# Idle products on TensorE between the router and the first expert's chunk

## The chip, the cores and the metric

The kernel runs on one core of a Trainium2 chip. The metric is the device time of one execution in microseconds (us); lower is better. The core has four computing engines that run their own instruction streams and meet at semaphores: TensorE (PE, with its weight loads listed as PEld), VectorE (DVE), ScalarE (ACT) and GpSimd (POOL); SyncE (SP) issues most DMA transfers. The profile also records which share of its full clock TensorE was granted: 1.00 is 2.4 GHz, 0.50 is 1.2 GHz.

## What is computed

Three layers in a row. Clustered attention (2 batches, 8 heads, 768 tokens, 64 features; a query sees the keys of its own cluster), a mixture of 8 experts of which each token takes one, and a layer with a rational activation:

```python
x = attn_out.transpose(0, 2, 1, 3).reshape(B * S, H * D)        # 1536 x 512
expert_idx = np.argmax(logits, axis=1)                          # one of 8 experts
for e in range(E):
    mask = expert_idx == e
    h = np.maximum(x[mask] @ w1[e], 0.0)                        # 512 -> 1024
    out[mask] = gate_w[mask, None] * (h @ w2[e])                # 1024 -> 512
h = x @ w_in                                                    # 512 -> 2048
g = (a0 + a1 h + a2 h^2 + a3 h^3) / (1 + |b0||h| + |b1| h^2 + 1e-6)
return g @ w_out                                                # 2048 -> 512
```

## The kernel before

**Attention** runs head by head, six steps of 128 queries each, until about 299 us. XO holds the result, 12 tiles of 128 tokens, each token's row ending with its share of the router's logits, its gate and its number.

**Router and sort.** DVE picks each token's expert, TensorE counts the tokens with two small products (L473, L474, into PS), and DVE works out the row at which each token stands once they are sorted by expert (pos_i), a table of chunk bounds (table), and four pieces of the first expert's low weight halves. POOL then sends the 12 tiles of XO to xs_dram, each row to its sorted place, with 12 indirect DMAs (L869); each one adds 16 to rows_sent when it has landed.

**Experts.** The sorted tokens are worked on in chunks of 256. For the first chunk SP waits for rows_sent to reach 16 * NT (NT is 12), then loads xs from xs_dram (load_chunk, L274). ACT scales it by the gate into xg (L702, two instructions, semaphore xs_scaled). TensorE turns it around with eight 128x128 transposes (`transposes(0)`, L481) into the two PSUM banks of tx_bank; ACT rounds them into XH (L706), DVE takes the remainder into XL (L1137), and only then (xl_done) the products of the first expert may start. All matrix products are made from two halves per operand, so each is three products (L485 to L487 in cut_products). A chunk has four groups of 24 products of the first matrix (`hidden`, 128x256 each), then the next chunk's transposes, then 96 products of the second matrix. ACT takes each group's result out of PSUM as HH (L720), DVE the remainder as HL.

SP brings the weights of expert e + 2 when expert e is used up; POOL cuts out their high halves (L802), DVE the low halves (L998). Each engine executes its stream in the order in which it is written, so what is queued on TensorE behind a wait starts after it. TensorE reads the chunk bounds of each pair of experts from table into registers at the head of the loop over pairs (L503, L202); these instructions belong to its sequencer and move no data through the array.

**The last layer** runs over six chunks of 256 tokens, with w_in and w_out as weights. Its first products wait for the last expert's results, cut in two halves (L734, L1171).

**idle.** The kernel already has a helper `idle(n)` that issues n products of no use on TensorE: bf16, 128x512, junk with itself, into obank (PSUM bank 7, `PS[:, 7, :]`). It is used between the first steps of the prologue, at 1.5 to 17 us (L432). Between the router and the experts nothing of that kind stands.

The lines that the change touches are these, at the end of TensorE's router part:

```python
            pe.wait_ge(table_done, 1)

            pe.drain().then_inc(tx_done, 1)
            transposes(0)
            with pe.Fori(0, E // 2) as ep:
```

Of the kernel before, what the change touches and what calls it, by code (L numbers as in the profile page):

```python
# [18 lines left out]
NT = TOK // P  # L19
# [33 lines left out]
def program(nc, q, k, v, cent, emb, tau, w1, w2, w_in, w_out, coef_a, coef_b, cst, tokid, out, dbg=None):  # L53
# [4 lines left out]
    with ExitStack() as ctx:  # L58
# [3 lines left out]
        def sem(name):  # L62
            return ctx.enter_context(nc.semaphore(name))
# [112 lines left out]
        rows_sent, xs_in, tok_in = sem("rows_sent"), sem("xs_in"), sem("tok_in")  # L176
# [22 lines left out]
        def bounds(eng, e, rows=(0, 1, 2)):  # L199

            bottom, top = (0, 1, 0), (E + 5, E + 6, TOK)
            return [nc.values_load(table[0:1, r, bass.ds(e, 1)], engines=[eng.engine], min_val=bottom[r], max_val=top[r],  # L202
                                   skip_runtime_bounds_check_because=WHY) for r in rows]
# [113 lines left out]
        def _(pe):  # L317
# [111 lines left out]
            def idle(n):  # L429

                for _ in range(n):
                    nc.tensor.matmul(obank, junk[:, 0:P], junk[:, :], start=True, stop=True)  # L432
# [44 lines left out]
            def transposes(i):  # L477
                pe.wait_ge(xs_scaled, 2 * i + 2)
                for c in range(KD):
                    for r in range(2):  # L480
                        last = nc.tensor.transpose(tx_bank[:, c * CH + r * P:c * CH + (r + 1) * P], xg[:, r, c * P:(c + 1) * P], ident)  # L481
                last.then_inc(tx_done, 1)

            def cut_products(o, wh, wl, xh, xl, first, last):
                nc.tensor.matmul(o, wh, xh, start=first, stop=False)  # L485
                nc.tensor.matmul(o, wh, xl, start=False, stop=False)  # L486
                return nc.tensor.matmul(o, wl, xh, start=False, stop=last)  # L487

            def hidden(o, piece, par, xpar):

                for f in range(2):
                    for c in range(KD):
                        m = slice(c * CH + f * P, c * CH + (f + 1) * P)
                        last = cut_products(o[:, f * CH:(f + 1) * CH], HIGH[par][:, piece, m], LOW[par][:, piece, m],
                                            XH[xpar][:, c, :], XL[xpar][:, c, :], c == 0, c == KD - 1)
                return last
# [2 lines left out]
            pe.wait_ge(table_done, 1)  # L499

            pe.drain().then_inc(tx_done, 1)
            transposes(0)
            with pe.Fori(0, E // 2) as ep:  # L503
                limits = [bounds(pe, 2 * ep + par, (0, 1)) for par in range(2)]
                for par in range(2):
                    e = 2 * ep + par
                    lo, hi = limits[par]
                    with pe.Fori(lo, hi) as i:
                        pe.wait_ge(xl_done, i + 1)
                        for fp in range(4):  # L510
                            pe.wait_ge(w_low, 8 * e + fp + 1)
                            hidden(PS[:, fp, :], fp, par, 0).then_inc(h_ps, 1)
                        transposes(i + 1)
                        for dp in range(2):

                            pe.wait_ge((y_act, y_dve)[dp], i + 1)
                            for d in range(2):
                                for f in range(8):
                                    if dp == 0 and d == 0 and f % 2 == 0:
                                        pe.wait_ge(hl_done, 4 * i + f // 2 + 1)  # L520
                                        pe.wait_ge(w_low, 8 * e + 5 + f // 2)
                                    m = slice((f % 2) * DM + (2 * dp + d) * P, (f % 2) * DM + (2 * dp + d + 1) * P)
                                    last = cut_products(PS[:, 6 + dp, d * CH:(d + 1) * CH], HIGH[par][:, 4 + f // 2, m],
                                                        LOW[par][:, 4 + f // 2, m], HH[:, f, :], HL[:, f, :], f == 0, f == 7)
                            last.then_inc(y_ps, 1)
# [720 lines left out]
```

## Time and profile before

| | |
|---|---|
| median of 3 runs | 818.55 us (818.03 to 818.58) |
| the profiled execution, its own time | 820.48 us |
| its span, first to last instruction | 818.3 us |
| around the span | 2.2 us |
| PE busy | 751.3 us (92%) |
| PEld busy | 698.8 us (85%) |
| DVE busy | 608.4 us (74%) |
| ACT busy | 464.8 us (57%) |
| POOL busy | 355.0 us (43%) |
| mean granted clock of TensorE | 0.965 |

The page of the profile gives busy time per engine, the span in 40 slices of about 20 us, the chain of work that ended last, and the costliest groups of instructions. The trace behind it answers closer questions: every instruction with its start, duration and what released it; busy time and granted clock in any stretch. Durations of matmuls that overlap in the array include the overlap, so the pace of a stream of products is read from the distance of their starts. What the views gave for this case stands two sections further down, in numbered groups.

### The profile page before, as it was taken

The page shows a single profiled execution, that of the slowest core. Times are in us where ns is not written, and L with a number is a line of the kernel's source. Part 1 is how long each engine was busy: PE and PEld are TensorE (multiplying, and loading weights), DVE is VectorE, ACT ScalarE, POOL GpSimd, SP SyncE. Part 2 cuts the span into 40 slices and gives each one's busy share as a digit, 9 for nine tenths or more (in the row PEclk, how much of TensorE's full clock was granted, in tenths as well). Part 3 has the DMA queues.
Part 4 walks back from the last instruction along what each step waited for, and adds up shares of the span by engine and source line. Part 5 has one row for each costly group of instructions (what it writes and reads, how often), then busy time and mean ns, then how long its engine had stood idle before and what let it go on. Part 6 is the DMA issues. An engine that isn't in the chain of part 4 may idle for free.

```text
span 818.3 us, 15459 instructions
## 1 busy us (share of the span) xinstructions
PE 751.3 (92%) x5289; PEld 698.8 (85%) x5290; DVE 608.4 (74%) x976; ACT 464.8 (57%) x878; POOL 355.0 (43%) x334
## 2 busy tenths in 40 slices
PE   7899999999999840799999999979999999999996
PEld 4899899989999740699999999979989999999995
DVE  4788888888888863356765666799987877877773
ACT  4677877777877850211222121257776776677672
POOL 3666757766566108204554243552232321322232
PEclk9899999999999975699999999999999999999999
DMA  9311112111110037225666544450000000000000
GB/s 270 80 32 30 39 29 48 29 29 38 39 48 1 1 107 280 62 95 183 211 234 234 171 168 176 158 206 1 1 26 1 14 14 2 26 0 26 0 26 26
DMA packets 67907, 64.66 MB, mean 79 GB/s; under 512 B 30872, under 2 KB 53528, under 8 KB 67872
## 3 DMA queue, kind: packets, MB, share of 16 engines
q1 hardware_dynamic: 65024, 57.29, 21.8%
q0 software_dynamic: 1920, 6.70, 2.1%
q8 instruction: 19, 0.31, 0.1%
q10 hardware_dynamic: 928, 0.23, 0.1%
q14 instruction: 16, 0.13, 0.0%
HBM read 56.92 MB, written 7.29 MB: 78 GB/s over the span
## 4 chain that ended last, share of the span: by engine, by line
PE 49%; issue 24%; DVE 13%; POOL 8%; ACT 3%; DMA 1%; POOLq 0%; DVEq 0%; ACTq 0%
PE PS L485 8%; PE PS L486 8%; PE PS L487 8%; PE PS L397 6%; POOL HL L878 5%; PE PS L371 3%; PE PS L372 3%; PE PS L356 3%; PE PS L357 3%; PE PS L338 3%; DVE NM L930 2%; DVE PTL L1014 2%; POOL xs_dram L869 2%; POOL out L887 1%; PE PS L380 1%
## 5 line engine op out<-in xcount | busy, mean ns | idle before, releaser
L485 PE MATMUL PS<-XH,w_high 128*128 128x256 f32 x640 | 183.3, 286 | 7.6 <-DVE XL L1171 3.6
L486 PE MATMUL PS<-XL,w_high 128*128 128x256 f32 x640 | 183.0, 286 | 0.0
L487 PE MATMUL PS<-XH,w_low 128*128 128x256 f32 x640 | 182.9, 286 | 0.0
L802 POOL TENSOR_SCALAR w_high<-w_raw 128x1024 fp32r<-128x1024 f32 x80 | 101.7, 1293 | 132.3 <-DMA w_raw<-in_moe_w 104.7
L878 POOL TENSOR_TENSOR HL<-U,HH 128x512 fp32r<-128x512 f32 x48 | 62.6, 1305 | 184.4 <-ACT HH L741 184.4
L485 PEld LDWEIGHTS PS<-XH,w_high 128*128 128x128 f32 x640 | 124.6, 195 | 10.5 <-issue 8.8
L486 PEld LDWEIGHTS PS<-XL,w_high 128*128 128x128 f32 x640 | 124.7, 195 | 1.7
L487 PEld LDWEIGHTS PS<-XH,w_low 128*128 128x128 f32 x640 | 124.6, 195 | 0.0
L1014 DVE TENSOR_TENSOR PTL<-PS,PTH 128x384 fp32r<-128x384 f32 x192 | 98.0, 551 | 35.3 <-ACT PTH L637 35.1
L998 DVE TENSOR_TENSOR w_low<-w_raw,w_high 128x1024 fp32r<-128x1024 f32 x80 | 112.9, 1441 | 9.3 <-issue 9.2
L637 ACT ACTIVATE PTH<-PS 128x384 fp32r<-128x384 f32 x192 | 84.9, 490 | 46.2 <-PE PS L397 45.4
L930 DVE TENSOR_REDUCE NM<-PS 128x1 f32<-128x768 f32 x96 | 90.9, 947 | 3.2 <-PE PS L357 3.2
L397 PE MATMUL PS<-consts,PR 128*128 128x128 f32 x576 | 84.0, 281 | 8.3 <-DVE PTL L1014 4.5
L610 ACT ACTIVATE PR<-PS,NM 128x768 f32<-128x768 f32 x96 | 87.0, 906 | 4.4 <-DVE NM L930 4.4
L397 PEld LDWEIGHTS PS<-consts,PR 128*128 128x128 f32 x576 | 67.0, 145 | 17.6 <-DVE PTL L1014 7.7
L720 ACT ACTIVATE HH<-PS 128x512 fp32r<-128x512 f32 x32 | 19.2, 599 | 109.1 <-PE PS L487 109.1
L485 PE MATMUL PS<-w_high,HH 128*128 128x512 f32 x192 | 75.6, 394 | 4.1 <-POOL HL L878 2.5
L486 PE MATMUL PS<-w_low,HH 128*128 128x512 f32 x192 | 75.3, 392 | 0.0
L487 PE MATMUL PS<-w_high,HL 128*128 128x512 f32 x192 | 74.7, 389 | 0.0
L356 PE MATMUL PS<-B,A 128*128 128x512 f32 x192 | 73.9, 385 | 0.8 <-POOL A L843 0.8
L485 PE MATMUL PS<-HH,w_high 128*128 128x256 f32 x256 | 73.1, 285 | 0.0
L486 PE MATMUL PS<-HL,w_high 128*128 128x256 f32 x256 | 72.4, 283 | 0.0
(170 smaller groups left out, 1701.5 us busy)
## 6 DMA issues: line engine op xcount, KB each, us to landing
w_raw<-in_moe_w SPq DMA_DIRECT2D x64, 512.0 KB, 8.0
xs<-xs_dram SPq DMA_DIRECT2D x9, 578.0 KB, 8.1
w_raw<-in_moe_w_in SPq DMA_DIRECT2D x8, 512.0 KB, 8.1
w_raw<-in_moe_w_out SPq DMA_DIRECT2D x8, 512.0 KB, 8.1
QK<-in_q SPq DMA_DIRECT2D x16, 192.0 KB, 3.0
V<-in_v SPq DMA_DIRECT2D x16, 192.0 KB, 2.3
QK<-in_k SPq DMA_DIRECT2D x15, 192.0 KB, 3.2
xs_dram<-zeros SPq DMA_DIRECT2D x1, 578.0 KB, 3.3
```

Of the source, the lines that this page charges most:

```text
L356: nc.tensor.matmul(o[:, lo:hi], A1[par][:, cols], B1[par][:, lo:hi], start=True, stop=False)
L397: last = nc.tensor.transpose(pt_bank[hf][:, j * P:(j + 1) * P], PR[i % 2][:, c:c + P], ident)
L485: nc.tensor.matmul(o, wh, xh, start=first, stop=False)
L486: nc.tensor.matmul(o, wh, xl, start=False, stop=False)
L487: return nc.tensor.matmul(o, wl, xh, start=False, stop=last)
L610: nc.scalar.activation(PR[i % 2][:, :], s_bank(i % 2), ACT.Exp, bias=NM[:, par, i:i + 1], accum_out=SM[:, par, i:i + 1]).then_inc(exp_done, 1)
L637: nc.scalar.activation(PTH[grp][:, 3 * hf:3 * hf + 3, at:at + P], pt_bank[hf].rearrange("p (a q) -> p a q", a=3), ACT.Copy).then_inc(pth_d ...
L802: return nc.gpsimd.tensor_scalar(HIGH[par][:, p, :], RAW[par][:, p, :], 1.0, 0.0, ALU.mult, ALU.add)
L878: nc.gpsimd.tensor_tensor(HL[:, g:g + 2, :].rearrange("p a t -> p (a t)"), U[j % 2][:, :], HH[:, g:g + 2, :].rearrange("p a t -> p (a t)") ...
L930: nc.vector.tensor_reduce(NM[:, par, i:i + 1], s_bank(i % 2), AX.X, ALU.max, negate=True).then_inc(max_done, 1)
L998: nc.vector.tensor_tensor(LOW[par][:, p, :], RAW[par][:, p, :], HIGH[par][:, p, :].bitcast(F32), ALU.subtract).then_inc(w_low, 1)
L1014: nc.vector.tensor_tensor(PTL[i // GT][:, 3 * hf:3 * hf + 3, at:at + P], pt_bank[hf].rearrange("p (a q) -> p a q", a=3), PTH[i // GT][:, 3 ...
```

## The change

After the `drain` that frees the transpose banks, TensorE waits until all 12 scattered tiles have landed in xs_dram (the same count of rows_sent on which SP waits before it loads the first chunk), runs nine idle products, then the first chunk's transposes as before, and behind them five more idle products. The other engines' streams are unchanged.

```diff
             pe.wait_ge(table_done, 1)
 
             pe.drain().then_inc(tx_done, 1)
+            pe.wait_ge(rows_sent, 16 * NT)
+            idle(9)
             transposes(0)
+            idle(5)
             with pe.Fori(0, E // 2) as ep:
                 limits = [bounds(pe, 2 * ep + par, (0, 1)) for par in range(2)]
```

TensorE's stream between the router's last count and the reading of the table, in rows of instruction order; `[waits ...]` names the semaphores that the instruction waits for, junk is the operand of the idle products and xg the scaled first chunk:

```order
 L474 MATMUL PS<-OE,upper_b 128x96
-L481 MATMUL PS<-consts,xg 128x128 [waits table_done,xs_scaled]
+L432 MATMUL PS<-junk 128x512 [waits table_done,rows_sent]
+L432 MATMUL PS<-junk 128x512 x8
+L481 MATMUL PS<-consts,xg 128x128 [waits xs_scaled]
 L481 MATMUL PS<-consts,xg 128x128 x7
-L503 UNCONDITIONAL_BRANCH
-L503 ISA
+L432 MATMUL PS<-junk 128x512 x5
+L506 UNCONDITIONAL_BRANCH
+L506 ISA
 L202 TENSOR_LOAD table
```

The transposes keep their own wait for xs_scaled; nine products and one wait now stand ahead of them, and five products between them and the register work of the loop over experts. Line numbers behind this place are three higher in the changed kernel.

## Rows read from the trace of the kernel before

**Rows 1.** The page, first part and granted clock in 40 slices of 20.5 us
```profile
PE 751.3 (92%) x5289; PEld 698.8 (85%) x5290; DVE 608.4 (74%) x976; ACT 464.8 (57%) x878; POOL 355.0 (43%) x334
...
PEclk9899999999999975699999999999999999999999
```
**Rows 2.** Who TensorE waited for from 341 us on: total, times, longest
```profile
PE PS L485 <- DVE XL L1171: 3.6, 1, 3.6
PE PS L485 <- POOL HL L878: 2.5, 2, 2.3
PE PS L485 <- ACT OUT L748: 1.6, 1, 1.6
PE PS L485 <- issue: 1.5, 3, 0.5
```
**Rows 3.** Busy time and granted clock by stretch: us, engines, PEclk, DMA share, GB/s
```profile
291.00:293.20 2.20, 1.01 (x10) 0.86 (x8) 1.51 (x4) 1.72 (x6) 0.00 (x0) 1.00 0.00 0
293.20:296.64 3.44, 3.30 (x10) 3.33 (x11) 0.34 (x2) 0.00 (x0) 0.00 (x0) 0.50 0.00 0
296.64:300.04 3.40, 1.42 (x9) 0.96 (x8) 1.15 (x5) 2.45 (x4) 0.00 (x0) 1.00 0.00 0
300.04:341.01 40.97, 8.14 (x37) 7.53 (x38) 14.86 (x46) 4.45 (x7) 21.70 (x20) 0.50 0.62 219
341.01:535.57 194.56, 189.42 (x1579) 188.65 (x1578) 126.57 (x113) 42.78 (x65) 75.02 (x56) 1.00 0.51 178
535.57:538.99 3.42, 3.42 (x18) 3.42 (x18) 3.42 (x3) 0.00 (x0) 2.49 (x2) 0.50 0.74 247
```
**Rows 4.** The chain that ended last, 322 to 336 us: start, us, what
```profile
322.72 2.81 DMA xs_dram<-XO,pos_i
325.54 3.80 DMA xs<-xs_dram
329.37 1.35 ACT xg L702 x2
330.76 1.98 PE PS L481 x8
332.76 1.03 ACT XH L706
333.82 1.24 DVE XL L1137
335.18 0.58 PE PS L485
```
**Rows 5.** TensorE in order of time, first products of the first expert
```profile
335.18 0.58 PE L485 MATMUL PS<-XH,w_high 128*128 128x256 f32 x1 [2.46 <-DVE XL L1137]
335.56 0.41 PE L486 MATMUL PS<-XL,w_high 128*128 128x256 f32 x1
335.77 0.41 PE L487 MATMUL PS<-XH,w_low 128*128 128x256 f32 x1
335.98 0.41 PE L485 MATMUL PS<-XH,w_high 128*128 128x256 f32 x1
```
**Rows 6.** ACT takes out the groups of 24 products, in order of time
```profile
340.70 0.60 ACT L720 ACTIVATE HH<-PS 128x512 fp32r<-128x512 f32 x1 [6.92 <-PE PS L487]
343.78 0.60 ACT L720 ACTIVATE HH<-PS 128x512 fp32r<-128x512 f32 x1 [2.48 <-PE PS L487]
...
346.66 0.60 ACT L720 ACTIVATE HH<-PS 128x512 fp32r<-128x512 f32 x1 [1.05 <-PE PS L487]
349.54 0.60 ACT L720 ACTIVATE HH<-PS 128x512 fp32r<-128x512 f32 x1 [2.28 <-PE PS L487]
```
**Rows 7.** Stretches between the scatter's end and the first group's end, as Rows 3
```profile
325.60:330.76 5.16, 0.00 (x1) 0.01 (x1) 0.00 (x0) 1.34 (x2) 5.16 (x6) 0.50 0.48 116
...
335.18:341.00 5.82, 5.82 (x27) 5.82 (x28) 1.23 (x1) 0.30 (x1) 0.00 (x0) 0.50 0.01 3
```
**Rows 8.** TensorE in order of time in the prologue, with idle products (junk)
```profile
12.37 3.60 PE L432 MATMUL PS<-junk 128*128 128x512 bf16 x8
15.77 0.85 PE L343 MATMUL PS<-ident_b,OH 128*128 128x128 bf16 x6
16.41 1.20 PE L432 MATMUL PS<-junk 128*128 128x512 bf16 x4
```
**Rows 9.** A later fall and rise of the clock, columns as Rows 3
```profile
20.20:23.58 3.38, 2.46 (x24) 2.19 (x23) 1.69 (x3) 1.46 (x3) 0.95 (x2) 1.00 0.72 157
23.58:30.40 6.82, 6.64 (x29) 5.96 (x28) 4.74 (x9) 3.73 (x8) 6.42 (x6) 0.50 0.01 2
30.40:33.80 3.40, 2.39 (x21) 2.05 (x20) 3.11 (x6) 2.91 (x6) 2.92 (x5) 1.00 0.21 58
```
**Rows 10.** TensorE's sequencer: reads of the table and head of the loop
```profile
L202 PEldq TENSOR_LOAD <-table x4: 302/320/503, 331.0 to 332.6; - x4
...
L503 PEldq MOVE  x1: 29/29/29, 330.8 to 330.8; - x1
```
**Rows 11.** TensorE in order of time at the last layer's start
```profile
531.17 0.28 PE L487 MATMUL PS<-HH,w_low 128*128 128x256 f32 x1
535.08 0.35 PE L485 MATMUL PS<-XH,w_high 128*128 128x256 f32 x1 [3.63 <-DVE XL L1171]
```

## What the change will do to the time

> **What bounds the kernel now.** I read the page first: TensorE is busy 92% of the span, and its granted clock is full in nearly every slice but a few, the deepest dip lying in the slices around 290 to 345 us [rows 1]. So the question is how long TensorE runs at half clock while it has work on the path to the end. The table of stretches dates this. The clock is at 0.50 from 300.04 to 341.01 us, then at 1.00 for 194.56 us [rows 3]. The chain of work that ended last says what that half clock touches: the last scattered tile lands at 325.5, then come the load of the chunk (3.80), ACT's scaling (1.35), eight transposes (1.98), ACT's XH (1.03), DVE's XL (1.24), and the first expert product at 335.18 [rows 4]. The first expert then runs without a gap, 27 products in 5.82 us at clock 0.50 [rows 7]. Behind 341 us TensorE has only 9.2 us of waits in all, most of them at the last layer's start [rows 2]; it is the bound there, and weights are loaded when it has used up the ones before, so an earlier first expert should move everything behind it by the same amount.
>
> **What the half clock costs.** Products start 0.21 us apart at half clock (335.56, 335.77, 335.98) [rows 5]. At full clock a group of 24 takes 2.88 us, the distance of ACT's releases at 343.78, 346.66 and 349.54 [rows 6], or 0.120 us a product. The price is 0.213 - 0.120 = 0.093 us a product (0.213 is 0.42 over two between 335.56 and 335.98, with the next digit from 27 products in 5.82 us, whose first is slower). The 27 products cost 27 x 0.093 = 2.5 us more than at full clock. That is all the change can win there; full clock is not twice the pace, since the weight loads of 128 columns keep the distance at 0.120.
>
> **Part one, nine products ahead of the transposes.** They start when the last tile has landed, about 325.6. In the prologue, eight such products took 3.60 us from first start to last end, and four later ones 1.20 [rows 8]. Taking out one product's 0.6 us of pipeline, the slow pace is 3.0 / 7 = 0.43 us: nine take 9 x 0.43 + 0.2 = 4.1 us and end at 329.7. The transposes are released by ACT at 330.7 [rows 4]. So they lie inside the 5.16 us in which TensorE did nothing [rows 7], with 1.0 us to spare: cost zero. If ACT's xg came a microsecond earlier or the rows landed as much later for TensorE alone, what exceeds that would be added. The added wait holds back nobody: the `drain` that ACT waits for stands ahead of it, and what is queued behind it needs xs, which is loaded only after the same count.
>
> **Part two, five products behind the transposes.** The transposes end at 332.73 and the five take 5 x 0.43 = 2.15 us at half clock: 334.9. The first expert product is released at 335.1 by DVE [rows 4]. The spare is 0.2 us, and more if the clock rises on the way. They write to PSUM bank 7; ACT and DVE read banks 4 and 5 meanwhile. Nothing in the trace shows that pair side by side; by the steps' own durations (1.03 and 1.24) [rows 4] I take no effect, and 0.1 us of delay as the other bound. The register work at the head of the expert loop must not be late: its four table reads ran from 331.0 to 332.9 [rows 10], beside the transposes, and so should run beside the idle products.
>
> **When will the clock rise?** Rises stand in the trace after 3.3 to 5.8 us of dense work: work began at 293.3 and the clock rose at 296.64; at 535.08 with the rise at 538.99 [rows 3, 11]; at 335.18 with the rise at 341.01 [rows 3, 5]. In the changed kernel TensorE is dense from 325.6 to 329.7, pauses 1.0 us, and is dense again from 330.76 through the five products and, after at most 0.3 us, the expert. Counted from 330.76 the rise is due at 334.1 to 336.6; counted from 325.6, before that. I take a rise by 335.2, since the first stretch has to count for something and the profiled execution before is the slowest rise of the three. Then the gain is 2.5 us. If the nine products alone bring the rise, the transposes too run fast, and with eight of them in about 1.1 us instead of 1.98 it is 3.4. If the unprofiled runs before rose after 3.3 rather than 5.8 us, there was only 3.3 x (0.093 / 0.213) = 1.4 us to win.
>
> The Trainium skill (TensorE: Matmul & The Clock Gate, Part 4: PE-mode transpose) speaks against this: it says that the full clock does not engage for transposes because they do not count as TensorE activity in the same way. The nearest rows here lean the same way without proving it: between 23.58 and 30.40 TensorE was busy 6.64 of 6.82 us with transposes and small products among others, and the clock stayed at 0.50 [rows 9]. If so, the dense stretch starts with the five products at 332.7.
>
> **The sum.** Nine products 0, wait 0, five products 0, first expert -2.5: the profiled execution would go from 820.48 to 818.0, and the median from 818.55 to 816.05. I say 816.0. The profiled execution is 1.9 us longer than the median, so some runs may have had less half clock to give back; the range keeps that.
>
> **Rivals.**
> *Partial.* The transposes or the pause don't count and the rise comes 3.3 to 5.8 us after 332.7, at 336.0 to 338.5. Saved is the stretch to 341.0, 2.5 to 5.0 us, of which 0.093 / 0.213 = 0.44 is time: 1.1 to 2.2 us, about 817.1. For it: the 6.82 us at half clock [rows 9]. Against: bf16 transposes and idle products alone ran on either side of the prologue's change of pace [rows 8].
> *Given back later.* At the last layer's start TensorE pauses from 531.4 to 535.08 [rows 11]; the clock falls at 535.57 and rises at 538.99 [rows 3], so 3.42 us of products run at half clock. If the new timing lets it fall during the pause and rise as late as in the first expert (5.8 us after the first product), it costs 2.4 x 0.44 = 1.0 us more, leaving 1.5: 817.1. It may as well fall better for us.
> *Nothing.* The clock rises when it did: 818.5. For it there is only that idle products with the same operand twice have not been seen here to bring a rise by themselves.
> *Slower.* The sequencer takes up the loop's register work only after the five products have gone through: 1.9 us for the table reads [rows 10] plus 0.5 us around them behind 334.9 gives a first product at 337.3, 2.1 us late; in that new pause the clock goes down or stays down, and the first expert pays the 5.8 us of half clock as before. 818.55 + 2.1 = 820.65. It decides from the point where reads queue behind matmuls rather than beside them; the reads beside the transposes [rows 10] speak against it.
>
> **How the numbers follow.** Full gain 0.67 (time 815.1 to 817.0, 816.0 likeliest), partial 0.14, given back later 0.07, nothing 0.08, slower 0.04. The range reaches from 814.9 (gain 3.4 and a little of the spread of the runs) to 818.0, which takes in full, partial and given-back cases and leaves out nothing and slower. A measurement of this kernel can tell about 0.2% (1.6 us) from no change. Faster by more needs under 816.9: nearly all of the full case and a third of the partial one, 0.69. Within 0.2%: the rest of these and the nothing case, 0.27. Slower by more: 0.04.
>
> **What would show each step.** Nine products start near 325.6 and end before 330.7, the transposes still released by ACT. The five end before XL does, and the first expert product is still released by DVE at 335.2 (at 334.3 if the transposes ran fast). The granted clock is 1.00 when it starts, and the first four of ACT's releases stand 2.88 us apart from the first on. The waits behind 341 us stay near 9.2 us. Wrong would be: a rise behind 336, a first product behind 335.4, or a longer stretch at 0.50 near 533.

## The result

The changed kernel took 816.42 us (median of 19 runs, 812.96 to 818.25) against 819.78 us for the kernel before (19 runs, 817.72 to 821.4): a ratio of 0.9961 with a 95% interval of 0.9953 to 0.997, that is 3.2 us faster (2.5 to 3.9). The forecast was a gain of 2.5 us, and 816.0 us. The profiled execution took 816.42 us, its span 814.3.

TensorE in order of time in the profile after (start, duration, operands, count; in brackets the idle time before and what ended it), to be read against [rows 4, 5]:

```profile
324.49 3.62 PE L432 MATMUL PS<-junk 128*128 128x512 bf16 x8 [24.84 <-DMA xs_dram<-XO,pos_i]
329.43 1.97 PE L481 MATMUL PS<-consts,xg 128*128 128x128 f32 x8 [1.32 <-ACT xg L705]
331.19 1.83 PE L432 MATMUL PS<-junk 128*128 128x512 bf16 x5
333.85 0.38 PE L485 MATMUL PS<-XH,w_high 128*128 128x256 f32 x1 [0.83 <-DVE XL L1140]
334.07 0.28 PE L486 MATMUL PS<-XL,w_high 128*128 128x256 f32 x1
334.19 0.28 PE L487 MATMUL PS<-XH,w_low 128*128 128x256 f32 x1
```

Nine products run before the transposes (the record of one is missing, eight stand there) and end 1.3 us before ACT releases these. Five run behind, and end 0.83 us before DVE's XL releases the first expert product. That one is released as before by DVE, but its successors start 0.12 us apart instead of 0.21 [rows 5]. The stretches of the same profile (length, busy time of PE, PEld, DVE, ACT, POOL, granted clock, DMA share, GB/s), to be read against [rows 3, 7]:

```profile
298.23:324.49 26.26, 0.34 (x3) 0.27 (x5) 12.60 (x45) 1.78 (x3) 15.90 (x15) 0.50 0.80 295
...
329.43:331.40 1.97, 1.97 (x9) 1.85 (x10) 0.00 (x0) 0.00 (x0) 0.86 (x1) 0.50 0.35 69
331.40:332.36 0.96, 0.96 (x3) 0.30 (x2) 0.00 (x0) 0.93 (x1) 0.00 (x0) 0.50 0.98 381
332.36:333.85 1.49, 0.66 (x3) 0.10 (x2) 1.22 (x1) 0.10 (x1) 0.00 (x0) 1.00 0.17 66
333.85:339.67 5.82, 5.82 (x48) 5.82 (x49) 3.05 (x3) 0.60 (x1) 0.00 (x0) 1.00 0.01 3
339.67:530.33 190.66, 186.37 (x1554) 185.57 (x1552) 122.75 (x110) 42.46 (x64) 74.24 (x56) 1.00 0.52 179
530.33:537.16 6.83, 6.00 (x28) 6.03 (x29) 6.81 (x5) 0.50 (x2) 3.92 (x3) 0.50 0.95 337
```

The clock rises at 332.36, while the five products run and 1.5 us ahead of the first expert product. In its first 5.82 us the expert starts 48 products, where it was 27 [rows 7]. ACT takes its first four groups at 337.02, 339.90, 342.78 and 345.66, 2.88 us apart from the first on. TensorE's waits behind 335 us are 7.9 us in all, where 9.2 stood behind 341 [rows 2]; the difference is in one wait for POOL's HL, 1.0 instead of 2.3. Further down the clock is low for 6.83 us instead of 3.42 [rows 3]; more on that below.

**Where the time went, by stretches.** Executions differ by some microseconds for reasons that lie ahead of the change: the first scatter of rows starts anywhere from 303.5 to 307.7 us in the fourteen traces of this study. So the traces are compared between marks: from the transposes' start to the first expert product, from there to the last layer's first product, and from there to the end of the span (us, worked out from the starts in each trace).

| kernel | idle products ahead of / behind the transposes | clock rises, us from the first expert product | transposes to first expert product | to the last layer | to the end |
|---|---|---|---|---|---|
| before | none | 5.8 after it | 4.42 | 199.90 | 283.2 |
| base16 | none | 5.0 after it | 4.42 | 199.35 | 283.2 |
| wait_only | none | 5.2 after it | 4.39 | 199.40 | 282.6 |
| nine_only | 9 / 0 | 5.7 after it | 4.43 | 199.59 | 282.5 |
| after | 9 / 5 | 1.5 ahead of it | 4.42 | 197.31 | 283.1 |
| both16 | 9 / 5 | 0.7 ahead | 4.43 | 197.10 | 283.2 |
| five_only | 0 / 5 | 0.4 ahead | 4.42 | 197.12 | 282.8 |
| five_again | 0 / 5 | 1.5 after it | 4.42 | 197.86 | 283.6 |
| three_behind | 0 / 3 | 1.4 ahead | 4.42 | 197.20 | 283.8 |
| twelve_five | 12 / 5 | 3.4 ahead | 3.60 | 197.23 | 282.3 |
| warm_all | 80 / 10 | 21.3 ahead | 3.55 | 197.22 | 282.3 |
| warm_ahead | 80 / 0 | fell 0.9 ahead, rose 5.9 after | 3.55 | 199.73 | 282.6 |
| late_idle | 9 / 5 | 1.2 ahead | 4.42 | 197.21 | 282.4 |
| twenty_behind | 9 / 20 | 3.6 ahead | 6.40 | 197.38 | 282.5 |

The profiled pair differs by 4.0 us of span: 1.6 us lies ahead of the first scatter (306.75 against 305.16) and has nothing to do with the change; 0.3 us of that is lost again on the way to the first product; 2.59 us lies in the experts; 0.1 us behind. The last column is the span less the start of the last layer's first product; for before that is 818.3 - 535.08. The kernels other than before and after are described in the next section.

### The profile page after: what moved, and what is told of

The parts are those of the page before. It is cut to its first block, busy times and chain, and to the rows that moved or that the text cites. A ratio compares the mean times of both kernels' runs of the same rounds, so it can differ in the third digit from the quotient of the medians.

```text
span 814.3 us, 15486 instructions
## 1 busy us (share of the span) xinstructions
PE 751.4 (92%) x5302; PEld 696.2 (86%) x5304; DVE 607.3 (75%) x976; ACT 464.4 (57%) x878; POOL 354.9 (44%) x334
## 4 chain that ended last, share of the span: by engine, by line
PE 49%; issue 24%; DVE 13%; POOL 8%; ACT 3%; DMA 1%; POOLq 0%; DVEq 0%; ACTq 0%
PE PS L485 8%; PE PS L487 8%; PE PS L486 8%; PE PS L397 6%; POOL HL L881 5%; PE PS L371 3%; PE PS L372 3%; PE PS L356 3%; PE PS L357 3%; PE PS L338 3%; DVE NM L933 2%; DVE PTL L1017 2%; POOL xs_dram L872 2%; POOL out L890 1%; PE PS L380 1%
```

## Experiments

Each kernel of this section holds the table of chunk bounds as 16-bit numbers, where the kernels before and after have 32-bit ones. The first pair tests this edit by itself.

### base16 and both16: the two kernels with the edit that all experiments share

```diff
-        table = sb("table", [1, 3, E], I32)
+        table = sb("table", [1, 3, E], mybir.dt.uint16)
```

> The kernel before with one edit: the table of chunk bounds is held as 16-bit numbers instead of 32-bit ones, which all later experiments share. No theory gives this a cost: the four reads of the table on TensorE took 0.3 to 0.5 us each beside the transposes. Expected: a ratio of 1.000 to the kernel before (within 0.001), the clock at 0.50 from about 300 us until 3 to 6 us after the first expert product.

> The changed kernel (nine idle products after the rows have landed, five behind the transposes) with the 16-bit table. Theory (clock): the first expert starts at full clock, ratio 0.996 to 0.997 to the kernel before (2.5 to 3.3 us), clock 1.00 at the first expert product. Rival (the gain lies in the code's place or in the table's reads, not in the clock): the ratio moves away from 0.996 by more than 0.001 with this edit.

Measured: base16 0.9996 (0.9984 to 1.0007), both16 0.9956 (0.9941 to 0.9971). No effect of the edit can be told from zero, and the gain of the change does not hang on the table's form.

### wait_only, nine_only, five_only: the parts alone

```diff
             pe.drain().then_inc(tx_done, 1)
+            pe.wait_ge(rows_sent, 16 * NT)    # wait_only, nine_only
+            idle(9)                           # nine_only
             transposes(0)
+            idle(5)                           # five_only
```

> Only TensorE's wait for the landed rows is added; no idle products. 16-bit table as in base16. Theory (clock): nothing changes, ratio 1.000 within 0.001, clock still 0.50 at the first expert product and for 3 to 6 us behind it. Rival (the wait's place alone moves the sequencer's work or the transposes): the ratio is at or below 0.997.

> The wait and the nine products ahead of the transposes, without the five behind them. 16-bit table. Theory (the whole stretch from the transposes on must be dense): TensorE stands still for about 2.4 us between the transposes and the first expert product, so the clock rises only after it in most executions: gain 0 to 1 us, ratio 0.999 to 1.000. Rival (nine products alone bring full clock and it lasts over the gap): the same gain as with both, ratio 0.996, and the clock at 1.00 before the transposes end.

> Only the five products behind the transposes; no wait and no nine. 16-bit table. Theory (transposes count as dense work): transposes and five products are 4.1 us of dense work ahead of the first expert product, the clock rises at 334 to 336.6, within 1.5 us of it: gain 1.9 to 2.6 us, ratio 0.997 to 0.998. Rival (transposes don't count, the nine are what brings the clock up): the dense work starts with the five at 332.7, the rise comes at 336 to 338.5: gain about 1 us, ratio 0.999.

Measured on one chip: wait_only 1.0001 (0.9989 to 1.0013), nine_only 0.9991 (0.998 to 1.0002), five_only 0.9964 (0.995 to 0.9979). The wait costs and brings nothing that can be told from zero, and neither do the nine alone. The five alone bring what the two together do, within the noise. nine_only's stretches, from the nine's start on, columns as above:

```profile
326.53:330.55 4.02, 4.02 (x9) 1.18 (x9) 0.00 (x0) 0.13 (x1) 4.02 (x5) 0.50 0.66 149
331.82:336.24 4.42, 1.97 (x8) 1.57 (x9) 1.23 (x1) 1.02 (x1) 0.97 (x1) 0.50 0.43 136
336.24:341.90 5.66, 5.66 (x26) 5.66 (x27) 1.23 (x1) 0.13 (x1) 0.00 (x0) 0.50 0.01 3
```

The nine end at 330.55 with the clock still at 0.50. TensorE works 1.97 of the next 4.42 us, and the first expert product starts into the same half clock as in the kernel before: 5.66 us of it. In five_only the dense stretch begins with the transposes:

```profile
327.65:331.70 4.05, 4.05 (x13) 2.30 (x13) 0.99 (x1) 1.02 (x1) 1.00 (x1) 0.50 0.47 148
331.71:332.07 0.36, 0.04 (x2) 0.01 (x1) 0.22 (x1) 0.00 (x0) 0.00 (x0) 1.00 0.00 0
332.07:337.90 5.83, 5.83 (x48) 5.83 (x49) 3.05 (x3) 0.60 (x1) 0.00 (x0) 1.00 0.01 3
```

Eight transposes and five idle products, 4.05 us without a gap, and the clock is at 1.00 when the expert begins. The rival held that the transposes don't count; then the dense work would have begun with the five at 329.4, and a rise 2.3 us later would be quicker than any the kernel before shows (3.3 to 5.8). The measured gain, 3.0 us (1.7 to 4.1), lies above the rival's 1 us as well; the theory had said 1.9 to 2.6.

### warm_all and warm_ahead: full clock before the chunk arrives

```diff
             pe.drain().then_inc(tx_done, 1)
+            idle(60)
             pe.wait_ge(rows_sent, 16 * NT)
-            idle(9)
+            idle(20)
             transposes(0)
-            idle(5)
+            idle(10)                          # warm_all; nothing in warm_ahead
```

> Idle products through the whole scatter: 60 ahead of the wait for the landed rows, 20 between it and the transposes, 10 behind them. 16-bit table. Theory (clock): the clock is 1.00 from the middle of the scatter on, the transposes take 0.9 to 1.1 us instead of 1.97, and the first expert product comes 0.9 us earlier and at full clock: gain 3.3 to 3.6 us in every execution, ratio 0.9955 to 0.996, a little better than with nine and five (0.9956 and 0.9961). Rival (the idle products cost the scatter or the chunk's load something): the stretch from the first scatter to the chunk's landing, 22.6 us before, grows by the amount that is lost.

> As warm_all, without the ten products behind the transposes: 60 and 20 ahead of them, then a pause of about 2.5 us before the first expert product. 16-bit table. Theory (products ahead work if they bring full clock, and the nine fail since they stop before that): the clock is at 1.00 from the scatter's middle and, as at the last layer's start, falls only around or after the first expert product: gain between 0.9 us (it falls there) and 3.3 us (it stays), ratio 0.996 to 0.999. Rival (only what stands behind the transposes counts): ratio 0.999, gain 0.9 us from the faster transposes alone.

Measured: warm_all 0.9955 (0.9939 to 0.9972), warm_ahead 0.9986 (0.9973 to 0.9998). In both the clock is up from about 313 us and the transposes take 1.09 us instead of 1.97:

```profile
325.46 4.49 PE L432 MATMUL PS<-junk 128*128 128x512 bf16 x20 [1.25 <-DMA xs_dram<-XO,pos_i]
330.80 1.09 PE L481 MATMUL PS<-consts,xg 128*128 128x128 f32 x8 [0.85 <-ACT xg L706]
331.73 2.32 PE L432 MATMUL PS<-junk 128*128 128x512 bf16 x10
334.35 0.38 PE L485 MATMUL PS<-XH,w_high 128*128 128x256 f32 x1 [0.30 <-DVE XL L1141]
```

That was warm_all. From first scatter to the first chunk's issue it took 18.82 us, as in base16: the idle products cost the scatter nothing. warm_ahead, same columns as the stretches above, is without the ten:

```profile
312.60:330.51 17.91, 15.66 (x72) 6.78 (x71) 0.81 (x1) 1.34 (x2) 15.40 (x17) 1.00 0.62 216
330.51:333.10 2.59, 1.09 (x8) 0.85 (x8) 0.41 (x1) 1.02 (x1) 0.89 (x1) 1.00 0.51 148
333.10:334.05 0.95, 0.00 (x0) 0.00 (x1) 0.82 (x1) 0.00 (x0) 0.00 (x0) 0.50 0.60 228
334.05:339.90 5.85, 5.85 (x27) 5.85 (x28) 1.23 (x1) 0.32 (x1) 0.00 (x0) 0.50 0.00 0
```

After 18 us at full clock, TensorE works 1.09 us on the transposes and then stands; 1.5 us into that pause the clock falls, and the expert pays the whole 5.85 us again. In this trace the transposes' end and the fall are at 331.60 and 333.11, and all that is left is the faster transposes (3.55 instead of 4.42 us to the first product); the ratio agrees, 1.1 us (0.2 to 2.2). So this rival was right: what stands between the transposes and the expert decides. Being at full clock before does not carry over the 2.5 us.

### three_behind and twenty_behind: how many

```diff
             transposes(0)
-            idle(5)
+            idle(3)      # three_behind (which has neither the wait nor the nine); idle(20) in twenty_behind
```

> As five_only, with three products behind the transposes instead of five; 16-bit table. TensorE then stands still for about 1.2 us ahead of the first expert product instead of 0.3 us. Theory (the pause ahead of the first expert product must go): part of the gain is lost, ratio 0.9970 to 0.9985, and from the first expert product to the last layer's first one it takes 197.3 to 199 us. Rival (some work there is enough, how long doesn't matter): as five_only, 0.9964 and 197.1 us.

> The changed kernel with 20 products behind the transposes instead of 5; 16-bit table. They outlast their cover: 5 of them take 1.8 to 2.2 us, the 15 more at full clock 15 x 0.216 = 3.2 us, so the first expert product comes about 2.7 us later than DVE's XL allows (the cover had 0.4 us to spare). Theory: gain 3.3 - 2.7 = 0.6 us, ratio 0.999, first expert product 2.4 to 3 us behind XL. Rival (idle products give way to real work): ratio 0.996.

Measured: three_behind 0.9975 (0.9961 to 0.999), twenty_behind 0.9986 (0.9974 to 0.9999). With three, the profiled execution still had the rise 1.4 us ahead of the first expert product and needed 197.20 us for the experts, all of the gain, as the rival said; the ratio lies where the theory had it (0.9970 to 0.9985). The twelve executions spread from 814.4 to 819.3 us with a median of 817.6, against 814.2 to 817.4 for five_only. A pause of 1.24 us ahead of the expert may let part of the executions miss the rise, but no trace shows one that did. The profiled execution took 818.5 us, more than the median, although it had the whole gain: its first scatter started late (306.9 us) and its last layer took 283.8 us. The intervals of three and five overlap, so whether three are worse than five stays open. With twenty the expert waits for idle products:

```profile
330.80 4.99 PE L432 MATMUL PS<-junk 128*128 128x512 bf16 x20
```

They end at 335.8 by the modelled end, and the first expert product starts at 335.44, 6.40 us after the transposes' start instead of 4.42: 2.0 us late (2.7 had been expected; the clock rose 1.0 us into them, earlier than assumed). Of about 3.2 us gained, 1.1 (0.1 to 2.1) is left. The products are free only up to their cover of 2.5 us.

### late_idle: the same cure at the last layer

```diff
+            idle(15, PS[:, 3, :])      # ahead of the last layer, into bank 3
             pe.wait_ge(y_act, total + 1)
             pe.wait_ge(y_dve, total + 1)
             layer_chunk(0, 0, start=True)
```

> The changed kernel with 15 more idle products in TensorE's pause of 3.6 us ahead of the last layer (into PSUM bank 3); 16-bit table. By the clock alone: the first products of the last layer run at full clock, 3.4 to 6 us of half clock give back 1.5 to 2.6 us. By the cover: DVE cuts four weight pieces there until 6.0 us behind the first product and is the bound behind it, so only what the first group ends later than that is won, 0 to 1.4 us; ratio 0.9940 to 0.9961, and 281.7 to 283.1 us from the last layer's first product to the end.

Measured: 0.997 (0.9957 to 0.9983), no better than without. It did what it says: no fall of the clock from 334 to 812 us in this trace, and the last layer's first product runs at full clock, released by DVE (idle products, DVE's weight pieces and that product):

```profile
529.24 3.19 PE L432 MATMUL PS<-junk 128*128 128x512 bf16 x14
...
532.48 6.31 DVE L1002 TENSOR_TENSOR w_low<-w_raw,w_high 128x1024 fp32r<-128x1024 f32 x4
532.81 0.35 PE L485 MATMUL PS<-XH,w_high 128*128 128x256 f32 x1 [0.39 <-DVE XL L1175]
```

But the stretch behind hangs on DVE too. DVE cuts the low halves of four weight pieces for 6.31 us and takes up the layer's elementwise work then, as soon as ACT has handed on TensorE's first group. In before that was

```profile
541.70 0.70 DVE L1188 TENSOR_TENSOR PS<-PS,AH 128x512 f32<-128x512 f32 x1 [0.64 <-ACT PS L767]
...
543.68 1.22 DVE L998 TENSOR_TENSOR w_low<-w_raw,w_high 128x1024 fp32r<-128x1024 f32 x1
...
549.27 2.34 DVE L998 TENSOR_TENSOR w_low<-w_raw,w_high 128x1024 fp32r<-128x1024 f32 x1
```

or 6.62 us behind the last layer's first product (541.70 - 535.08), with 0.64 us of waiting. In late_idle it is 5.89 us (538.70 - 532.81), with no wait: TensorE's first 24 products started in 2.95 us instead of 4.44, and 0.7 of these 1.5 us reached DVE. Yet from the last layer's first product to the end it took 815.23 - 532.81 = 282.4 us, inside the 282.3 to 283.8 us of all kernels without it. What hid the 0.7 us is the time of the next two weight pieces that DVE cuts between its elementwise work: 1.22 + 2.33 us here, 1.22 + 2.34 in before, 1.49 + 1.33 in nine_only, 1.25 + 1.33 in after. In all fourteen traces the last column of the table is the start of that first elementwise instruction, plus these two durations, plus 273.0 to 273.1 us. Why the pieces take longer in some executions is not shown.

So the estimate by the clock alone (1.5 to 2.6 us) failed. The one by the cover holds for the stretch (281.7 to 283.1 us forecast, 282.4 measured, 0 to 1.4 us won), while the ratio missed its range (0.9940 to 0.9961). A gain of 0.7 us is too small for the times to show.

### twelve_five and five_again: what work ahead of the transposes needs

```diff
             pe.wait_ge(rows_sent, 16 * NT)
-            idle(9)
+            idle(12)                          # twelve_five; five_again is five_only once more
             transposes(0)
```

> The changed kernel with twelve products ahead of the transposes instead of nine, so that they end about when the transposes are released (5.1 us of products in a gap of 5.3 us): no pause between products and transposes; 16-bit table. Theory (work ahead of the transposes pays only when it brings full clock, and the pause of 1.3 us behind the nine is what stops that): in a part or all of the executions the clock is at 1.00 during the transposes, which then take 1.1 us instead of 1.97, and the gain grows by up to 0.9 us over five_only of the same call. Rival (work ahead of the transposes adds nothing at this length): same as five_only within 0.001, the transposes take 1.97 us.

> five_only once more, on the same chip as twelve_five: five products behind the transposes and nothing ahead of them. Ratio 0.9955 to 0.997. Theory and rival expect the same of it; it is what twelve_five is compared with, and with the changed kernel's ratio (0.9956 and 0.9961) it bounds what the nine add: 0 within 0.001 if they never bring the clock up.

Measured on one chip: twelve_five 0.9958 (0.9944 to 0.9972), five_again 0.9962 (0.9947 to 0.9976). The profiled execution of twelve_five:

```profile
325.64 5.30 PE L432 MATMUL PS<-junk 128*128 128x512 bf16 x12 [24.36 <-DMA xs_dram<-XO,pos_i]
331.01 1.14 PE L481 MATMUL PS<-consts,xg 128*128 128x128 f32 x8
331.99 1.24 PE L432 MATMUL PS<-junk 128*128 128x512 bf16 x5
334.61 0.38 PE L485 MATMUL PS<-XH,w_high 128*128 128x256 f32 x1 [1.38 <-DVE XL L1140]
```

Without a pause behind the products ahead, the rise came at 331.2, the transposes took 1.14 us and the first expert product came 3.60 us after their start, 0.82 us sooner than in the changed kernel. In time the two kernels can't be told apart. five_again shows the spread of the rise: 1.5 us after the first expert product this time, and 197.86 us for the experts, 0.7 more than five_only.

## Why the prediction was right, and where not

**Bound, price and path: right.** TensorE's half clock on the first expert was what the change removed. The price, 27 products times 0.093 us = 2.5 us, is 2.59 us in the profiled pair. Over the table, the four kernels without products between the transposes and the expert, and at half clock before them, take 199.35 to 199.90 us for the experts, the eight with full clock in time 197.1 to 197.4 (late_idle took 197.2, twenty_behind 197.4): 2.3 us on the mean. The weight loads, given in the prediction as the reason why full clock is not twice the pace, were not tested.

**The measured gain is larger than the sum**, 3.2 us (2.5 to 3.9) against 2.5. The one addition seen is an earlier rise that speeds the transposes by 0.8 us; it showed in twelve_five, and in none of the traces with nine. Whether some unprofiled executions of the changed kernel have it, or whether the rest is the scatter of the attention part and of the last layer, stays open; the forecast is at the interval's edge.

**Costs of nothing: right.** The nine end 1.3 us before the transposes' release (1.0 forecast), the five 0.83 us before the expert's (0.2 forecast, more with a rise on the way). In wait_only the wait has no cost that can be told from zero.

**What the nine are for: not shown to be needed.** The step "the first stretch has to count for something" did not hold up as a condition. five_only has no nine, its clock rises 4.05 us after the transposes' start and ahead of the expert, and it gains as much; nine_only gains 0.7 us with an interval from -0.2 to 1.6. The forecast came out right since the stretch from the transposes on is dense enough by itself, which was the other way of counting in the prediction (334.1 to 336.6, from 330.76); that the nine were included was not what made it right. Whether the nine bring the rise forward a little stays open: it comes 2.8 to 3.8 us after the transposes' start in the four traces with nine ahead and five or more behind (twenty_behind, after, late_idle, both16), and 3.0, 4.1 and 6.0 us after it in the three without (three_behind, five_only, five_again). The times show no difference.

**Partial: not what happened in the changed kernel.** Its clock rose 1.2 us after the first of the five products, not 3.3 to 5.8. The rule of the Trainium skill (TensorE: Matmul & The Clock Gate, Part 4: PE-mode transpose) that transposes do not count as activity in the same way does not decide here. In five_only the clock rises 2.3 us after its first idle product and 4.05 us after the first transpose, and with the fp32 transposes of this kernel the rise behaved as if they did count. In three_behind it came 1.0 us after the transposes' end and 3.0 us after their start. five_again alone would fit the rival: there the rise came 4.25 us after the first idle product, and 0.7 us of the gain was missing. [Rows 9] had leaned the other way; that stretch holds other, smaller products as well.

**Given back later: the event came, and luck covered it.** A longer stretch at 0.50 near 533 was one of the signs of being wrong, and it is there: in the profiled execution after, the clock was low for 6.83 us at the last layer, 3.4 more than before, until 6.0 us behind the first product. The rival's price for that was 1.0 us. TensorE's first 24 products there started in 5.25 us instead of 4.44, and DVE's elementwise work began 7.47 us behind the first product instead of 6.62: 0.85 us later. In the profile after:

```profile
530.83 6.31 DVE L1001 TENSOR_TENSOR w_low<-w_raw,w_high 128x1024 fp32r<-128x1024 f32 x4
538.63 0.70 DVE L1191 TENSOR_TENSOR PS<-PS,AH 128x512 f32<-128x512 f32 x1 [1.49 <-ACT PS L770]
...
540.62 1.25 DVE L1001 TENSOR_TENSOR w_low<-w_raw,w_high 128x1024 fp32r<-128x1024 f32 x1
...
546.22 1.33 DVE L1001 TENSOR_TENSOR w_low<-w_raw,w_high 128x1024 fp32r<-128x1024 f32 x1
```

The end still came 283.1 us after the first product against 283.2, since the two later weight pieces took 2.6 us here and 3.6 in before, a difference that also stands between kernels without products behind the transposes (2.8 us in nine_only, 3.6 in base16). The other two traces with a late rise there, five_again and three_behind, did pay: 283.6 and 283.8 us, where the ten others without products at that place took 282.3 to 283.2. Of the eight kernels with products behind the transposes and none at the last layer, three show the long stretch in their profiled execution; of the five with none behind the transposes, none does. That is too few to say whether the change brings it about.

**Nothing and slower: refuted.** The clock rose, and the table reads of TensorE's sequencer ran beside the transposes and not behind the five products; the first is at 329.7, 0.3 us after the transposes' start:

```profile
L202 PEldq TENSOR_LOAD <-table x17: 298/304/499, 329.7 to 525.7; - x17
```

## What to carry to other kernels

Work of no use pays on TensorE where it closes the pause right in front of the dense stretch, on top of real work that already borders on it; it must stay within what that pause covers (five products were free, twenty cost 2.0 us), and in warm_ahead the full clock reached earlier was lost again, since the pause stayed. Before filling another pause, look which engine the stretch behind it waits for: at the last layer it was DVE, only 0.7 us of the 1.5 us that TensorE gained reached it, and no gain could be seen in the times. For changes of a few microseconds, compare traces between marks around the change, since the rest of the execution scatters by as much.

## What the runs showed that was not expected

- The clock fell 1.5 us into a pause that followed 18 us at full clock and 1.09 us of transposes (warm_ahead). In the kernel before it outlasted a pause of 3.6 us that followed dense products, and fell 0.5 us behind it [rows 3, 11]. But the same pause, behind the same products, has the fall 2.8 us after its start in after and 1.9 us in five_again: the moment of the fall scatters from one execution to the next.
- Full clock is worth 1.78 times the pace, not twice, on these 128x256 products: 0.213 us against 0.120 us from start to start. No run here shows why.
- 90 idle products during the scatter and the chunk's load left these at 18.82 and 5.37 us, as in base16 (18.82 and 5.36).
